# Expert tiles of 224 tokens (128 and 96) in place of 256

## What was changed

The tile becomes `TT` = 224 rows, a half of 128 and one of 96. `LT` = 256 stays the size of what is loaded and cleared, so the DMAs of rows keep their shape. `MORE`, the most further tiles that the list can hold, grows from 12 to 14, and `put_at` moves into a buffer that is free by then. Views of PSUM, the transposes, and the second half of `down` and `weigh` are cut to the 224 rows.

```diff
--- before.py
+++ after.py
@@ -47,12 +47,14 @@
     FT = F // P
     F2 = w_pieces.shape[0] * w_pieces.shape[3] // KT
     F2T = F2 // P
-    TT = 2 * P
+    HALVES = (P, 96)
+    TT = sum(HALVES)
+    LT = 2 * P
     MORE = -(-(NT * P) // TT)
     XT = MORE + 2
     TILES = E + XT
     LAST = (4, 2)
-    REG = NT * P + TT
+    REG = NT * P + LT
     XW = DM + 2
     GATE, TOKEN = DM, DM + 1
     GT = 4 * P
@@ -166,7 +168,7 @@
         end_f = sb("end_f", [P, XT])
         end_at = sb("end_at", [P, TILES])
         start_at = sb("start_at", [P, TILES])
-        put_at = sb("put_at", [P, TILES, 2])
+        put_at = hot[:].rearrange("p t e -> p (t e)")[:, 0:2 * TILES].rearrange("p (t h) -> p t h", h=2)
         empty = sb("empty", [P, TILES, 2])
         early = sb("early", [P, TILES])
         n_early = sb("n_early", [P, 1])
@@ -437,7 +439,7 @@
                     body(a, t, a * S + t)
 
         def x_tile(sp, t, par, row):
-            sp.dma_start(x_tok[:, par], sorted_rows[bass.ds(row, TT), :].rearrange("(h p) n -> p h n", p=P)
+            sp.dma_start(x_tok[:, par], sorted_rows[bass.ds(row, LT), :].rearrange("(h p) n -> p h n", p=P)
                          ).then_inc(x_loaded[par], 16)
 
         def load_w1(sp, e, par):
@@ -522,7 +524,7 @@
                     if b == 0 and 1 <= c <= 4:
                         sp.wait_ge(zero_rows, 1)
                         for e in range((c - 1) * E // 4, c * E // 4):
-                            sp.dma_start(sorted_rows[(e + 1) * REG:(e + 1) * REG + TT, :].rearrange("(h p) n -> p h n", p=P),
+                            sp.dma_start(sorted_rows[(e + 1) * REG:(e + 1) * REG + LT, :].rearrange("(h p) n -> p h n", p=P),
                                          y_tok[:]).then_inc(tails_cleared, 16)
                     if (b, c) == (1, 3):
                         load_w1(sp, 0, 0)
@@ -950,7 +952,7 @@
             listed(dve, nc.vector.tensor_tensor(of_all[:], of_all[:], nth[:], ALU.subtract))
             listed(dve, nc.vector.tensor_scalar(count[:, E:TILES], of_all[:], 0.0, float(TT), ALU.max, ALU.min))
             listed(dve, nc.vector.tensor_tensor(row_f[:], row_f[:], nth[:], ALU.add))
-            listed(dve, nc.vector.tensor_scalar(row_f[:], row_f[:], float(G * REG - TT), None, ALU.min))
+            listed(dve, nc.vector.tensor_scalar(row_f[:], row_f[:], float(G * REG - LT), None, ALU.min))
             listed(dve, nc.vector.tensor_copy(tile_row[:], row_f[0:1, :]))
             listed(dve, nc.vector.tensor_copy(tile_expert[:], expert_f[0:1, :]))
             listed(dve, nc.vector.tensor_scalar(n_early[:], extra_end[:, E - 1:E], float(E), None, ALU.add))
@@ -1302,7 +1304,7 @@
                             t = t0 + par
                             with sp.If(t < n_used):
                                 e = sp.value_load(tile_expert[0:1, bass.ds(t - E, 1)], min_val=0, max_val=E - 1)
-                                row = sp.value_load(tile_row[0:1, bass.ds(t - E, 1)], min_val=0, max_val=G * REG - TT)
+                                row = sp.value_load(tile_row[0:1, bass.ds(t - E, 1)], min_val=0, max_val=G * REG - LT)
                                 sp.wait_ge(h_done[NHB - 1], now(t - 1))
                                 sp.sem_inc(sp_go, 1)
                                 load_w1(sp, e, par)
@@ -1313,8 +1315,8 @@
                                 sp.wait_ge(xe_turned, now(t - 2))
                                 sp.wait_ge(x_kept, now(t - 2))
                                 sp.sem_inc(sp_go, 1)
-                                end = sp.value_load(tile_end[0:1, bass.ds(t - E, 1)], min_val=0, max_val=G * REG - TT)
-                                sp.dma_start(sorted_rows[bass.ds(end, TT), :].rearrange("(h p) n -> p h n", p=P), zeros[:]
+                                end = sp.value_load(tile_end[0:1, bass.ds(t - E, 1)], min_val=0, max_val=G * REG - LT)
+                                sp.dma_start(sorted_rows[bass.ds(end, LT), :].rearrange("(h p) n -> p h n", p=P), zeros[:]
                                              ).then_inc(end_cleared, 16)
                                 sp.wait_ge(end_cleared, (t - E) * 16 + 16)
                                 sp.sem_inc(sp_go, 1)
@@ -1396,7 +1398,7 @@
                 def x_high(t):
                     act.wait_ge(xe_turned, now(t))
                     act.wait_ge(h_done[NHB - 1], now(t - 1))
-                    nc.scalar.activation(xe_hi[:, 0:2, :], ps_x[:].rearrange("p (j n) -> p j n", j=2), ACT.Copy)
+                    nc.scalar.activation(xe_hi[:, 0:2, :], ps_x[:, 0:2 * TT].rearrange("p (j n) -> p j n", j=2), ACT.Copy)
                     nc.scalar.activation(xe_hi[:, 2, :], x_parts[2], ACT.Copy).then_inc(xe_high, 1)
 
                 def w2_to_high(t, n):
@@ -1409,7 +1411,7 @@
                     for n in range(NHB):
                         act.wait_ge(h_done[n], now(t))
                         nc.scalar.activation(h_hi[:, n * HB:(n + 1) * HB, :],
-                                             ps_h[n][:].rearrange("p (f n) -> p f n", f=HB),
+                                             ps_h[n][:, 0:HB * TT].rearrange("p (f n) -> p f n", f=HB),
                                              ACT.Relu).then_inc(h_high[n], 1)
                         if n < 2 and split:
                             w2_to_high(t, n)
@@ -1514,7 +1516,7 @@
 
                 def x_low(t):
                     dve.wait_ge(xe_high, now(t))
-                    nc.vector.tensor_tensor(xe_lo[:, 0:2, :], ps_x[:].rearrange("p (j n) -> p j n", j=2),
+                    nc.vector.tensor_tensor(xe_lo[:, 0:2, :], ps_x[:, 0:2 * TT].rearrange("p (j n) -> p j n", j=2),
                                             xe_hi[:, 0:2, :].bitcast(F32), ALU.subtract)
                     nc.vector.tensor_tensor(xe_lo[:, 2, :], x_parts[2], xe_hi[:, 2, :].bitcast(F32),
                                             ALU.subtract).then_inc(xe_split, 1)
@@ -1529,7 +1531,7 @@
                     for n in range(NHB):
                         piece = slice(n * HB, (n + 1) * HB)
                         dve.wait_ge(h_high[n], now(t))
-                        nc.vector.scalar_tensor_tensor(h_lo[:, piece, :], ps_h[n][:].rearrange("p (f n) -> p f n", f=HB),
+                        nc.vector.scalar_tensor_tensor(h_lo[:, piece, :], ps_h[n][:, 0:HB * TT].rearrange("p (f n) -> p f n", f=HB),
                                                        0.0, h_hi[:, piece, :].bitcast(F32), ALU.max,
                                                        ALU.subtract).then_inc(h_split[n], 1)
                         if n < 2 and split:
@@ -1542,8 +1544,9 @@
 
                 def weigh(t, h):
                     dve.wait_ge(y_half[h], now(t))
-                    nc.vector.scalar_tensor_tensor(y_tok[:, h, 0:DM], ps_out2[h][:, 0:DM], y_tok[:, h, GATE:GATE + 1],
-                                                   y_tok[:, h, 0:DM], ALU.mult, ALU.add).then_inc(y_written[h], 1)
+                    rows = slice(0, HALVES[h])
+                    nc.vector.scalar_tensor_tensor(y_tok[rows, h, 0:DM], ps_out2[h][rows, 0:DM], y_tok[rows, h, GATE:GATE + 1],
+                                                   y_tok[rows, h, 0:DM], ALU.mult, ALU.add).then_inc(y_written[h], 1)
 
                 def two_tiles(m, split):
                     for par in range(2):
@@ -1706,8 +1709,9 @@
                     pe.wait_ge(xe_split, now(t - 1))
                     for j in range(KT):
                         for h in range(2):
-                            mm = nc.tensor.transpose(x_parts[j][:, h * P:(h + 1) * P],
-                                                     x_tok[:, par, h, j * P:(j + 1) * P], ident[:])
+                            rows = HALVES[h]
+                            mm = nc.tensor.transpose(x_parts[j][:, h * P:h * P + rows],
+                                                     x_tok[0:rows, par, h, j * P:(j + 1) * P], ident[0:rows, 0:rows])
                     mm.then_inc(xe_turned, 1)
 
                 def up(t, par):
@@ -1728,8 +1732,8 @@
 
                 def down(t, h):
                     pe.wait_ge(y_written[h], now(t - 1))
-                    dst = ps_out2[h][:, 0:DM]
-                    toks = slice(h * P, (h + 1) * P)
+                    dst = ps_out2[h][0:HALVES[h], 0:DM]
+                    toks = slice(h * P, h * P + HALVES[h])
                     for f in range(FT):
                         if h == 0 and f % HB == 0:
                             pe.wait_ge(h_split[f // HB], now(t))
```

## The program it belongs to

```python
# attention (per batch b, head h, step t), B=4, H=8, S=768, D=48
cur = einsum('bhd,bhe->bhde', u * k[t], v[t])
y[t] = einsum('bhd,bhde->bhe', r[t], state + cur)
state = w * state + einsum('bhd,bhe->bhde', k[t], v[t])

# experts: x is y as 3072 rows of 384; E=8 experts, F=1024
do_compute = x @ w_skip > 0                  # the other rows pass through
xc = x[do_compute]
e_idx = argmax(xc @ w_gate, axis=1)          # one expert a row
gate_w = softmax(xc @ w_gate)[e_idx]
for e in range(E):
    h = maximum(xc[e_idx == e] @ w1[e], 0.0)
    y[e_idx == e] = gate_w * (h @ w2[e])
out[do_compute] = xc + y

# dense stage, d_ff=2048
h = x @ w_in
g = h * tanh(log1p(exp(h)))                  # h itself where h > 20
out = g @ w_out
```

## The kernel as it stood

| | |
|---|---|
| time, median of 3 runs | 750.51 us (749.57 to 755.25) |
| profiled execution, its own time | 750.47 us |
| its span | 748.7 us |
| mean granted clock of TensorE | 0.974 of full speed |
| TensorE matmul busy | 696.8 us, 93% |
| VectorE busy | 522.0 us, 70% |
| ScalarE busy | 478.6 us, 64% |
| GpSimd busy | 194.0 us, 26% |
| matmuls of `up`, 128x256, 3 x 192 | 287 to 288 ns each |
| matmuls of `down`, 128x384, 3 x 128 | 338 to 345 ns each |

### Profiler output for the unedited kernel

The page is one execution under the profiler, slowest core; times in us unless marked ns, Lnnn a source line. Parts: engine busy times, 40 slices in busy tenths (PEclk is TensorE's granted clock), DMA queues, the critical chain, the costliest instruction groups (busy, mean ns, idle before and its releaser), DMA issues.

```text
span 748.7 us, 11958 instructions
## 1 busy us (share of the span) xinstructions
PE 696.8 (93%) x4424; PEld 650.3 (87%) x4424; DVE 522.0 (70%) x604; ACT 478.6 (64%) x775; POOL 194.0 (26%) x173
## 2 busy tenths in 40 slices
PE   4999999928999999899699999999999999999994
PEld 4999989928999999888499999999999999999984
DVE  6888888666666666727666677777666777777682
ACT  2878788933665556434856766666676667666672
POOL 6466678630222333600000300030030003001202
PEclk9999999977999999999899999999999999999997
DMA  8978978335677775210010101011000101000001
GB/s 283 315 262 293 340 267 282 108 107 185 219 269 261 250 266 202 71 49 0 1 43 1 42 1 43 0 42 42 0 32 11 42 0 42 0 1 12 32 1 42
DMA packets 36815, 83.42 MB, mean 111 GB/s; under 512 B 4074, under 2 KB 19580, under 8 KB 36770
## 3 DMA queue, kind: packets, MB, share of 16 engines
q1 hardware_dynamic: 31728, 70.85, 28.0%
q0 software_dynamic: 4096, 11.77, 4.2%
q10 hardware_dynamic: 946, 0.21, 0.3%
HBM read 67.89 MB, written 15.79 MB: 112 GB/s over the span
## 4 chain that ended last, share of the span: by engine, by line
PE 79%; DVE 8%; issue 4%; ACT 3%; DMA 2%; POOL 2%; POOLq 0%; ACTq 0%; DVEq 0%; SPq 0%
PE ps_h L1784 8%; PE ps_h L1786 8%; PE ps_h L1785 8%; PE ps_out L1802 4%; PE ps_out L1800 4%; PE ps_y L1110 4%; PE ps_out L1801 4%; PE ps_out L1738 3%; PE ps_out L1740 3%; PE ps_h L1723 3%; PE ps_out L1739 3%; PE ps_h L1725 3%; PE ps_h L1724 3%; PE ps_att L1074 2%; PE ps_kv L1086 2%
## 5 line engine op out<-in xcount | busy, mean ns | idle before, releaser
L1381 POOL DMA_INDIRECT out_rows<-res,ids x24 | 40.9, 1706 | 378.7 <-ACT res L1467 332.0
L1484 ACT ACTIVATE h<-ps_h 128x512 f32<-128x512 f32 x96 | 56.4, 598 | 119.2 <-PE ps_h L1786 87.1
L1784 PE MATMUL ps_h<-x_hi,both_hi 128*128 128x512 f32 x288 | 113.3, 393 | 3.2 <-ACT h L1484 3.2
L1786 PE MATMUL ps_h<-x_hi,both_lo 128*128 128x512 f32 x288 | 113.0, 392 | 0.0
L1785 PE MATMUL ps_h<-x_lo,both_hi 128*128 128x512 f32 x288 | 112.7, 391 | 0.0
L1677 DVE SCALAR_TENSOR_TENSOR n<-e 128x2048 f32<-128x2048 f32 x24 | 55.0, 2292 | 45.6 <-ACT e L1488 45.6
L1673 DVE TENSOR_SCALAR e<-h 128x2048 f32<-128x2048 f32 x24 | 29.4, 1227 | 71.5 <-ACT h L1484 71.5
L1784 PEld LDWEIGHTS ps_h<-x_hi,both_hi 128*128 128x128 f32 x288 | 54.5, 189 | 14.5 <-issue 3.9
L1786 PEld LDWEIGHTS ps_h<-x_hi,both_lo 128*128 128x128 f32 x288 | 54.5, 189 | 11.9
L1785 PEld LDWEIGHTS ps_h<-x_lo,both_hi 128*128 128x128 f32 x288 | 54.4, 189 | 10.7
L1723 PE MATMUL ps_h<-xe_hi,w_hi 128*128 128x256 f32 x192 | 55.3, 288 | 2.1 <-DVE xe_lo L1519 2.1
(11 more groups left out here) (222 smaller groups left out, 1877.0 us busy)
## 6 DMA issues: line engine op xcount, KB each, us to landing
turned_in<-in_turned_rk SPq DMA_DIRECT2D x24, 512.0 KB, 4.5
w_raw<-in_moe_w SPq DMA_DIRECT2D x8, 1536.0 KB, 9.1
w_in<-in_moe_w SPq DMA_DIRECT2D x8, 1536.0 KB, 6.7
rk_in<-in_rows_rk SPq DMA_DIRECT2D x24, 384.0 KB, 4.7
v_in<-in_rows_v SPq DMA_DIRECT2D x24, 256.0 KB, 5.7
both_raw<-in_w_pieces SPq DMA_DIRECT2D x8, 768.0 KB, 4.8
x<-sorted_rows SPq DMA_DIRECT2D x6, 772.0 KB, 4.4
sorted_rows<-y_tok SPq DMA_DIRECT2D x8, 386.0 KB, 8.2
```

The source lines that it names most:

```text
L1484: nc.scalar.activation(h2[:, q % 2, f, :], ps_h2[f][:], ACT.Copy).then_inc(h2_ready[f], 1)
L1784: nc.tensor.matmul(ps_h2[f][:], win_hi[:, j, cols], x2_hi[:, j, :], start=(j == 0), stop=False)
L1786: mm = nc.tensor.matmul(ps_h2[f][:], win_lo[:, j, cols], x2_hi[:, j, :], start=False, stop=(j == KT - 1))
```

## On the chip

About level: a run takes 0.29% less time than it did.

The changed kernel took 749.5 us at the median of 20 runs (745.89 to 751.48), the kernel before, measured beside it in 20 runs, 751.25 us (747.25 to 755.25): a ratio of 0.9971, with a 95% interval of 0.9957 to 0.9985, so 2.2 us less (1.1 to 3.2). The direction was the forecast one. The size was about a third of the forecast 6.2 us in the first measurement and two thirds of it in the second, and the first median lies 0.5 us above the range's slow end of 749.0 us.

What follows compares the result with a forecast made beforehand. TensorE was taken to bound the experts' stage. Some 4 to 6 us from six middle tiles, up to 2 from the first and little from the last made about 6.2 us off 750.5: 744.3 us, range 741.0 to 749.0.

Steps and rivals of the forecast that it cites:

- TensorE bounds the experts' stage, and what leaves its stream leaves the time: Middle tile of the experts' stage: TensorE busy for all 17.40 us, VectorE 11.60, ScalarE 10.69, so less TensorE work saves time.
- No extra tile, read from the bytes of the scatters: Experts' tile list: fullest tile wrote 0.32 MB, some 207 rows, under 224, so eight tiles as before.
- A middle tile would save 0.7 to 0.95 us: First product, 72 matmuls a tile: starts go from 0.12 to 0.107-0.110 us apart, some 4 to 6 us over six tiles.
- The first tile, at a lower clock, may give up to 2 us: First tile of the experts' stage, run at a lower clock: a saving of up to 2 us.
- Most of the last tile's share would be lost: Last tile: PE is idle in its stretch, busy 11.94 of 13.20 us, so most of its saving would not show.
- Evictions and the longer list are free: Experts' stage: evictions of 448 columns for 512 lie off the path; the longer list costs VectorE well under 1 us.
- The way to a slower kernel, matmuls under 256 columns at 0.19 us each: fp32r matmuls lose a column a cycle; 576 matmuls add some 40 us: 791 us; chance of over 1% slower 0.14.

## Looking back

### Why the prediction was wrong

The change made the kernel 2.2 us faster in one measurement (ratio 0.9971, interval 0.9957 to 0.9985) and 4.2 us in a second (0.9944, 0.9924 to 0.9965). The forecast was 6.2 us, from 750.5 to 744.3 us, with a range whose slow end, 749.0 us, lay 0.5 us under the first median of 749.5. The traces put the gain that the change itself causes at about 4.0 us. The main cause is that the load of the 128 weight columns, and no longer the streamed columns, sets the distance between the matmuls of the first product. With 224 columns streamed they start 0.111 us apart, with only 160 columns streamed they still started 0.111 us apart, and with 160 columns and 64 weight columns 0.075 us apart. The step that failed is the size of the saving in a middle tile: it was put at 0.7 to 0.95 us and measured 0.48.

- **TensorE bounds the experts' stage, and what leaves its stream leaves the time: right.** It was busy for 17.00 of 17.00 us in middle tiles after the change too, and a tile ended as much earlier as its products did. The kernel with only the first product narrowed measured 3.2 us less (1.3 to 5.0).

- **No extra tile, read from the bytes of the scatters: right.** The first product has 3 x 192 matmuls after as before. The fullest tile's 0.32 MB in rows of 1,544 bytes, some 207 tokens, fit 224.

- **A middle tile would save 0.7 to 0.95 us: mis-sized, and this is most of the miss.** The prediction took 0.107 to 0.110 us as the new distance, with the weight load as a possible floor and the number from the distance of transposes with 128 columns, and set it against 0.12 us. The new distance was 0.1115 us. The old one was lower than assumed as well: 72 matmuls took 8.45 or 8.64 us, which is 0.1174 or 0.120 us each, so a distance read from one tile of the slower kind overstated it. The product went from 8.54 to 8.03 us, 0.51 us less. The transposes gave 0.03 us, the second product took 0.06 us back, and a tile ended 0.48 us shorter: 2.9 us over six tiles, not 4 to 6. Why the second product grew was not tried; both of its halves did, also the one that kept its 128 weight columns.

  That the transposes gave nearly the right number was luck. After the change half of them move 96 columns and still load 128 weight columns (96x128 in the row of loads), and the distance fell to 0.10 us on average, from 0.43/4 to 0.40/4 us for the first four. By the start times of the single ones it is 0.11 us behind a transpose with 128 columns and 0.086 us behind one with 96, though the next one loads 128x128 weights in full. A price of loading 128 weight columns would have held it at 0.107. Their loads are another case too, 141 ns against 188 in the products. After, in a middle tile, and the group of the narrow ones' loads between 205 and 297 us:

```profile
285.87 0.56 PE L1713 MATMUL ps_x<-ident,x_tok 128*128 128x128 f32 x4
286.27 0.36 PE L1713 MATMUL ps_xb<-ident,x_tok 128*128 128x128 f32 x2
...
L1713 PEld LDWEIGHTS ps_x<-ident,x_tok 96*128 96x128 f32 x10 | 1.4, 141 | 0.0
```

  For the products, the weight loads of other widths show the floor: 64 weight columns load in 135 ns, 96 in 161 and 128 in 188, two cycles a column, or 256 cycles for 128. The Trainium skill, "TensorE: Matmul & The Clock Gate", section "LDWEIGHTS (loading the stationary operand)", gives the load as the number of weight columns divided by 1.2, in ns, which is 107 ns for 128 columns. The slope of 27 ns for 32 columns agrees with it (its figure gives 26.7), and the measured distance of 0.111 us lies 4 ns above the 107. The 188 ns that a load lasts here, and the shorter loads of the transposes, are not in that figure.

- **The first tile, at a lower clock, may give up to 2 us: mis-sized.** It gave 0.4 to 0.5 us, and none of it at the lower clock. At the lower level, 1.2 GHz, the matmuls start 0.213 us apart with 256 columns and 0.213 us apart with 224, which is 256 cycles both times. The trace before could not show that this is a floor, since 256 columns at a cycle each are 256 cycles as well. The two first profiles differ by more in this product (11.27 and 9.85 us), because the clock came back 11 matmuls later in the one before. The fair comparison is between traces in which it came back after the same 16 matmuls or so: 10.31 us in the changed kernel with its tile of 256 put back, 9.85 and 9.80 us in the changed kernel.

- **Most of the last tile's share would be lost: wrong, on the other side.** From its first product to the dense stage's transposes it took 15.60 in place of 16.31 us (15.70 in a second trace), so it kept 0.6 to 0.7 us, more than a middle tile.

- **Evictions and the longer list are free: right.** With the tile put back to 256 tokens and the list of 14 and the moved buffer left in, the kernel took 752.17 against 752.01 us (ratio 1.0007, 0.9984 to 1.0030, which would hide up to 2.3 us). Its first product started no later than in a kernel without the longer list. VectorE and ScalarE were busy for 11.18 and 10.34 of 17.00 us in the stage after, far from binding.

- **The way to a slower kernel, matmuls under 256 columns at 0.19 us each: did not come.** They start 0.111 us apart. A matmul got a little cheaper, only its columns dearer, since the weight load costs the same.

Put together, 0.4 us in the first tile, six middle tiles of 0.48 us and 0.7 us in the last make 4.0 us, where the forecast had 6.2. The second measurement, 4.2 us, agrees with that; the first, 2.2 us (1.1 to 3.2), is lower. The forecast's base of 750.5 us was a median of three runs, where twenty gave 751.25. Taken off that base, 2.2 us give 748.3 us, inside the range: that the time lay 0.5 us outside says little, and the size of the gain is the real miss. Single executions of one kernel scatter by 5.6 us (745.89 to 751.48 us), more than the gain. The stretches at the lower clock differ from profile to profile: one at 20 us and one at 312 us were each in one of the two first traces only. What part of a measurement they make is left open; the dense stage gave nothing back that shows (427.8 us before, 428.4 and 428.3 us after, from its first matmul to the end).

### What to carry to other kernels

For a stream of fp32r matmuls that each load their own 128 weight columns, shrinking the moving side below 256 columns stops paying: going from 256 to 224 gave 6% of that product's time for 12.5% of its columns, and going on to 160 gave nothing. To go lower, the weight columns have to shrink too; that one load for several matmuls would also do it was not tried. Before pricing such a cut, take the distance between starts over whole products and not from one pair, and price the new distance as the larger of two things, the streamed columns and twice the weight columns, both in cycles (at full clock 11 to 32 cycles came on top here). Take a floor from instructions of the same kind: transposes gave nearly the right number here by chance. If further tiles depend on data, the bytes of the scatters tell the counts.

### What the runs showed of the hardware

- In the fp32r products a weight load costs two cycles more for each weight column: 188 ns for 128 columns, 161 for 96, 135 for 64. A load of a transpose with 128 weight columns took 141 ns.
- At 1.2 GHz the distance between such matmuls, with one shape in a row, is exactly the larger of the streamed columns and twice the weight columns, in cycles: 0.213 us (256 cycles) for 256, 224 and 160 streamed columns with 128 weight columns, 0.133 us (160 cycles) for 160 with 64.
- At 2.4 GHz the same shapes take a little more than that: 0.117 to 0.120 us for 256 with 128, 0.111 us (267 cycles) for 224 or 160 with 128, 0.075 us (179 cycles) for 160 with 64.
- The same first product of 72 matmuls on 256 columns takes 8.45 and 8.64 us in turn, tile by tile, before the change (8.48 and 8.64 with the tile of 256 put back); with 224 columns it takes 8.03 us in every tile. What the 0.19 us hang on was not tried.
